# Gate logits from split parts, and logits and token turns moved between products of the gated stage

### What is the reference?

```python
# gated block: x is the attention's output, 4 x 576 x 512
h = gelu(x @ w_in)                       # 1024 columns
u, v = h[..., :512], h[..., 512:]
v_n = (v - mu) / sqrt(var + 1e-6) * g_ln
v_s = einsum('ts,bsd->btd', w_sg, v_n) + b_sg[None, :, None]
x2 = x + (u * v_s) @ w_out
# routing and experts: x2 is the input
logits = x2 @ w_gate                     # 8 columns
local_gate = sigmoid(x2 @ w_local)       # 1 column
# a token takes the previous token's expert where local_gate >= 0.5, else argmax(logits)
out = softmax(logits)[e] * (relu(x2 @ w1[e]) @ w2[e])
```

### What was edited?

It does five things. The gate weights are split once into a high and a low part that stand side by side in 18 columns (`wgate_hl`). x2 is split too: ScalarE writes its high part for each group of the projection, VectorE its low part. The logits of a half batch are then four FP32R products of 18 columns (high x2 by both parts of the weights) and four of nine columns (low x2 by the high part), and a product with a small constant matrix (`fold_gate`) turns them and adds the two sets of nine. Between batches, `tokens(b)` no longer follows `vees(b + 1)`: its pieces are called after the first groups of it, the logits after group 0, the turn of the logits after group 1, and one token turn after each of groups 1 to 5; ScalarE's copies are placed likewise. In the last batch the first half's logits are called before the projection's last group, an activation on ScalarE runs Exp once ahead of the logit copies, and the copies of turned tokens are issued after the routing's two exponentials. The experts' load semaphores are shared by places of the ring.

```diff
+        wgate_hl = sb("wgate_hl", [P, KT, 2 * (E + 1)], F32R)
+        fold_gate = sb("fold_gate", [2 * (E + 1), E + 1], F32)
...
-        logT = mb("logT", [E + 1, SP], F32)
+        logT = mb("logT", [2 * (E + 1), SP], F32)
...
 # ScalarE
+            def x2_highs(b):
+                for n in range(2 * KT):
+                    m, cols = n % KT, halves[n // KT]
+                    act.wait_ge(proj_out, 2 * KT * b + n + 1)
+                    nc.scalar.copy(high_x2(b, m, cols), x2T[:, m, cols]).then_inc(x2_high, 1)
...
+                def after(group):
+                    if group == 0:
+                        logits_copy(b, 0)
+                        logits_copy(b, 1)
+                        act.wait_ge(x2_stored, 16 * (FROM + 2 * b))
+                        stand_alone(act)
+                    if 0 <= group - 1 < ST:
+                        token_out(act, b, group - 1)
...
                 gated_high(b)
-                gelus(b + 1)
-                tokens_out(b)
+                x2_highs(b)
+                gelus(b + 1, tokens_out(b))
             gated_high(B - 1)
-            tokens_out(B - 1)
+            x2_highs(B - 1)
+            act.wait_ge(x2_high, 2 * KT * B)
+            nc.scalar.activation(exp_warm[:, :], high_x2(B - 1, 0, slice(0, 1)).bitcast(F32), ACT.Exp)
+            logits_copy(B - 1, 0)
+            logits_copy(B - 1, 1)
...
 # VectorE, in residuals(b), one group behind the residual sum
+            def x2_rest(b, n):
+                m, cols = n % KT, halves[n // KT]
+                dve.wait_ge(x2_high, 2 * KT * b + n + 1)
+                nc.vector.tensor_sub(x2T_l[:, m, cols], x2T[:, m, cols], high_x2(b, m, cols).bitcast(F32)).then_inc(x2_low, 1)
...
 # TensorE
+            def logits(b, n):
+                pe.wait_ge(x2_low, 2 * KT * b + KT * (n + 1))
+                if n == 0:
+                    pe.wait_ge(logits_left, FROM + b)
+                for kk in range(KT):
+                    nc.tensor.matmul(obank[0:2 * (E + 1), n, 0:HALF], wgate_hl[:, kk, :], high_x2(b, kk, halves[n]),
+                                     start=(kk == 0), stop=False)
+                for kk in range(KT):
+                    mm = nc.tensor.matmul(obank[0:E + 1, n, 0:HALF], wgate_hl[:, kk, 0:E + 1], x2T_l[:, kk, halves[n]],
+                                          start=False, stop=(kk == KT - 1))
+                mm.then_inc(logits_mm, 1)
...
-                    mm = nc.tensor.transpose(obank[:, 0, 16 * t:16 * t + E + 1], logT[:, P * t:P * (t + 1)],
-                                             ident[0:E + 1, 0:E + 1])
+                    mm = nc.tensor.matmul(obank[:, 0, 16 * t:16 * t + E + 1], logT[:, P * t:P * (t + 1)],
+                                          fold_gate[:, :], start=True, stop=True)
...
+            def tokens(b):
+                def after(group):
+                    if group == 0:
+                        logits(b, 0)
+                        logits(b, 1)
+                    if group == 1:
+                        turn_logits(b)
+                    if 0 <= group - 1 < ST:
+                        turn_token(b, group - 1)
+                return after
...
                 mix(b)
                 project(b)
-                vees(b + 1, b)
-                tokens(b)
+                vees(b + 1, b, between=tokens(b))
             mix(B - 1)
-            project(B - 1)
-            tokens(B - 1)
+            project(B - 1, between=lambda group: logits(B - 1, 0) if group == 2 * KT - 2 else None)
+            logits(B - 1, 1)
+            turn_token(B - 1, 0)
+            turn_logits(B - 1)
+            for m in range(1, ST):
+                turn_token(B - 1, m)
...
 # ScalarE, routing
             nc.scalar.activation(rexp[:, :, :], rdiff[:, :, :], ACT.Exp).then_inc(route_exp, 1)
+            act.wait_ge(x2_stored, 16 * (FROM + 2 * (B - 1)))
+            for m in range(ST):
+                token_out(act, B - 1, m)
```

More of the change, by code:

```diff
@@ L100, in moe_block @@
         raws.close()
+        same_place = ExitStack()
+        x2T_h = tensors(same_place)("x2T_h", [P, PAIRS, S], F32R)
+        same_place.close()
         xT = fb("xT", [P, PAIRS, S], F32)
@@ L153, in moe_block @@
         x2T = mb("x2T", [P, KT, S], F32)
+        x2T_l = vn_l[:, :, :].rearrange("p a n -> p (a n)")[:, 0:KT * S].rearrange("p (k n) -> p k n", k=KT)
+        exp_warm = mb("exp_warm", [P, 1], F32)
         x2 = mb("x2", [P, ST, DM], F32)
@@ L305, in moe_block @@
         proj_out = sem("proj_out")
+        gate_split = sem("gate_split")
+        x2_high = sem("x2_high")
+        x2_low = sem("x2_low")
         logits_mm = sem("logits_mm")
@@ L321, in moe_block @@
         slots_summed = sem("slots_summed")
-        expert_in = [sem(f"expert_in{e}") for e in range(E)]
+        expert_in = [sem(f"expert_in{u}") for u in range(LOWS)]
         experts_ready = sem("experts_ready")
@@ L951, in _ @@
                     pe.wait_ge(low_done, ST)
-        CONSTS = 6 + 9
+        CONSTS = 6 + 9 + 3
         MIX, PROJ, VEE, YOU = 0, 2 * KT, 4 * KT, 4 * KT + ST
@@ L992, in _, with high_x2, token_out @@
                 store_x2(b)
+        def high_x2(b, m, cols):
+            return x2T_h[:, bass.ds(b * KT + m, 1), cols].rearrange("p a n -> p (a n)")
+        def token_out(act, b, m):
+            r = rows_of[m]
+            act.wait_ge(x2_turned, ST * b + m + 1)
+            nc.scalar.copy(x2[0:r, m, :], tbank[0:r, m % 2, :]).then_inc(x2_out, 1)
         @block.scalar
@@ L1001, in x_high, with gelus @@
                     nc.scalar.copy(x_h[:, :, cols], xT[:, bass.ds(b * KT, KT), cols]).then_inc(xh_done, 1)
-            def gelus(b):
+            def gelus(b, between=lambda group: None):
                 for m in range(ST):
@@ L1006, in gelus @@
                     nc.scalar.activation(vn[:, m, :], sbank[:, (VEE + m) % 4, :], ACT.Gelu_apprx_tanh).then_inc(vu_out, 1)
+                    between(m)
                 for n in range(2 * KT):
@@ L1010, in gelus @@
                                          ACT.Gelu_apprx_tanh).then_inc(vu_out, 1)
+                    between(ST + n)
                     if n == 1:
@@ L1022, in gated_high, with logits_copy @@
                     nc.scalar.copy(g_h[:, n % KT, halves[n // KT]], uT[:, n % KT, halves[n // KT]]).then_inc(gh_done, 1)
-            def tokens_out(b):
[L1026 to L1034, removed]
+            def x2_highs(b):
[3 more added lines that the diff above has]
+                    nc.scalar.copy(high_x2(b, m, cols), x2T[:, m, cols]).then_inc(x2_high, 1)
+            def logits_copy(b, n):
+                act.wait_ge(logits_mm, 2 * b + n + 1)
+                nc.scalar.copy(logT[:, halves[n]], obank[0:2 * (E + 1), n, 0:HALF]).then_inc(logT_done, 1)
+            def tokens_out(b):
+                def after(group):
[7 more added lines that the diff above has]
+                return after
             act.sem_inc(x2_out, FROM)
             x_high(0)
+            act.wait_ge(misc_in, 48)
+            nc.scalar.copy(wgate_hl[:, :, 0:E + 1], wgate[:, :, :]).then_inc(gate_split, 1)
             gelus(0)
@@ L1113, in residuals @@
                                             ALU.add).then_inc(proj_out, 1)
+                    if n >= 1:
+                        x2_rest(b, n - 1)
+                x2_rest(b, 2 * KT - 1)
             def logits_out(b):
@@ L1125, in _ @@
             norms(0)
+            dve.wait_ge(gate_split, 1)
+            nc.vector.tensor_sub(wgate_hl[:, :, E + 1:2 * (E + 1)], wgate[:, :, :],
+                                 wgate_hl[:, :, 0:E + 1].bitcast(F32)).then_inc(gate_split, 1)
             with dve.Fori(0, B - 1) as b:
@@ L1151, in free, with vees @@
                     pe.wait_ge(what, value)
-            def vees(b, step, first=False):
+            def vees(b, step, first=False, between=lambda group: None):
                 for m in range(ST):
@@ L1174, in mix, with project @@
                                   slice(P * m, P * (m + 1)), halves[n // KT]).then_inc(mixed_mm, 1)
-            def project(b):
+            def project(b, between=lambda group: None):
                 for n in range(2 * KT):
@@ L1183, in project, with turn_token @@
                                   slice(P * m, P * (m + 1)), halves[n // KT]).then_inc(proj_mm, 1)
[L1185 to L1204, removed]
+                    between(n)
+            def logits(b, n):
[9 more added lines that the diff above has]
+                mm.then_inc(logits_mm, 1)
+            def turn_token(b, m):
+                pe.wait_ge(x2_out, FROM + ST * b + max(m - 1, 0))
+                r = rows_of[m]
+                if r < P:
+                    stand_alone(pe)
+                for kk in range(KT):
+                    mm = nc.tensor.transpose(tbank[0:r, m % 2, P * kk:P * (kk + 1)],
+                                             x2T[:, kk, P * m:P * m + r], ident[:, :])
+                mm.then_inc(x2_turned, 1)
             def turn_logits(b):
@@ L1218, in _ @@
```

(14 more changed lines are left out.)

### What did one profiled run look like?

One profiled execution on the slowest core, in us unless ns is written; L12 is line 12 of the kernel. 1 busy time (PEld: TensorE's weight loads), 2 busy tenths in 40 slices (PEclk: granted clock), 3 DMA queues, 4 the chain that ended last, 5 costly groups with the idle time before them and its releaser, 6 DMA issues.

```text
span 810.0 us, 15674 instructions
## 1 busy us (share of the span) xinstructions
PE 754.3 (93%) x5035; PEld 651.3 (80%) x5036; DVE 460.7 (57%) x1021; ACT 346.2 (43%) x750; POOL 200.0 (25%) x374
## 2 busy tenths in 40 slices
PE   4699999999799999999999987899999999999992
PEld 2589888888588998987988967688888888887772
DVE  7689999888526435425523547647364564554221
ACT  2477877787433044035134123344334434251110
POOL 4268888654400000000000002111212212212121
PEclk9999999999999999999999999899999999999997
DMA  6724323441000001001001039616345454301010
GB/s 161 231 64 93 89 67 77 93 91 35 17 0 1 2 1 59 0 0 58 0 0 58 2 130 357 246 46 238 108 174 173 166 193 167 120 28 53 18 52 12
DMA packets 80927, 70.45 MB, mean 87 GB/s; under 512 B 61353, under 2 KB 61353, under 8 KB 80843
## 3 DMA queue, kind: packets, MB, share of 16 engines
q1 hardware_dynamic: 76874, 58.52, 23.3%
q0 software_dynamic: 4000, 11.28, 4.1%
HBM read 59.72 MB, written 11.90 MB: 88 GB/s over the span
## 4 chain that ended last, share of the span: by engine, by line
PE 90%; DVE 4%; issue 2%; DMA 1%; ACT 1%; SPq 1%; POOL 0%; POOLq 0%; ACTq 0%; DVEq 0%
PE sbank L1143 28%; PE sbank L1745 11%; PE sbank L1747 10%; PE sbank L1746 10%; PE tbank L780 6%; PE sbank L809 4%; PE sbank L810 3%; PE obank L853 3%; PE obank L780 3%; PE obank L859 2%; PE obank L1191 2%; PE tbank L1730 1%; PE tbank L1770 1%; PE obank L1770 1%; PE obank L864 1%
## 5 line engine op out<-in xcount | busy, mean ns | idle before, releaser
L1541 POOL DMA_INDIRECT out_dram<-y,sid x25 | 25.3, 1011 | 217.0 <-DVE y L1706 213.9
L1530 POOL COPY gid<-slots 128x1 int32 (+1 forms) x25 | 7.3, 293 | 287.9 <-DVE slots L1420 278.0
L1745 PE MATMUL sbank<-w_high,xsT_h 128*128 x184 | 74.8, 406 | 1.9 <-DVE xsT_l L1670 1.7
L1245 DVE TENSOR_TENSOR w_low<-w_low,w_high (+1 forms) x64 | 74.0, 1219 | 0.4 <-ACT w_high L1610 0.4
L1746 PE MATMUL sbank<-w_high,xsT_l 128*128 x184 | 72.5, 394 | 0.0
L1747 PE MATMUL sbank<-w_low,xsT_h 128*128 x184 | 72.4, 394 | 0.0
L584 ACT ACTIVATE probs<-sbank,nmax 128x128 f32<-128x128 f32 (+3 forms) x128 | 67.4, 534 | 11.0 <-DVE nmax L687 10.8
L1745 PE MATMUL sbank<-w_high,hidT_h 128*128 x176 | 70.8, 402 | 0.2
L809 PE MATMUL sbank<-k,q 128*128 128x256 f32 (+1 forms) x192 | 68.7, 370 | 0.9 <-ACT probs L584 0.9
L1610 ACT CAST w_high<-w_low (+1 forms) x64 | 62.3, 1051 | 16.6 <-SPq L1499 16.6
L1747 PE MATMUL sbank<-w_low,hidT_h 128*128 x176 | 68.8, 391 | 0.0
(11 more groups left out here) (253 smaller groups left out, 1948.1 us busy)
## 6 DMA issues: line engine op xcount, KB each, us to landing
w_low<-in_moe_w_dram SPq DMA_DIRECT2D x16, 2048.0 KB, 13.8
k_raw<-in_k_dram SPq DMA_DIRECT2D x32, 128.0 KB, 2.5
q_raw<-in_q_dram SPq DMA_DIRECT2D x32, 128.0 KB, 2.5
v_raw<-in_v_dram SPq DMA_DIRECT2D x32, 128.0 KB, 2.3
x_dram<-x SPq DMA_DIRECT2D x4, 1024.0 KB, 4.4
win_raw<-in_moe_w_in_dram SPq DMA_DIRECT2D x1, 2048.0 KB, 8.9
wsg_raw<-in_moe_w_sg_dram SPq DMA_DIRECT2D x1, 1152.0 KB, 5.9
wout_raw<-in_moe_w_out_dram SPq DMA_DIRECT2D x1, 1024.0 KB, 11.3
```

The costliest lines, as they stand in the source:

```text
L1245: nc.vector.tensor_sub(w, w.bitcast(F32), piece(w_high, high_place, i).bitcast(F32)).then_inc(wlow_done, 1)
L1745: nc.tensor.matmul(dst, xh, wh, start=first, stop=False)
```

### How fast was the old version?

| what | value |
|---|---|
| time, median of 3 runs | 812.16 us (811.87 to 814.43) |
| span of the profiled execution | 810.0 us |
| TensorE busy | 754.3 us (93%) |
| VectorE busy | 460.7 us (57%) |
| ScalarE busy | 346.2 us (43%) |
| share of L1143 (split products) in the chain that ended last | 28% |
| share of L1191 (logit products) in that chain | 2% |

### What did the forecast say?

The prediction took TensorE to bound the kernel in the gated stage. A gain of 0.5 us per batch, 1.5 us in all, plus 0.3 us at the end made 1.8 us: 810.3 us, range 807.9 to 812.6.

### Did it help?

Slower: a run takes 1.2% more time than it did.

| | kernel before | changed kernel |
|---|---|---|
| time, median | 812.1 us (811.87 to 814.43, 4 runs) | 821.36 us (820.37 to 822.33, 4 runs) |
| ratio | | 1.0116, 95% interval 1.0098 to 1.0134 |
| span of the profiled execution | 810.0 us | 818.6 us |
| TensorE busy | 754.3 us | 756.3 us |

What follows compares the result with a forecast made beforehand.

Steps and rivals of the forecast that it cites:

- this wait: Ahead of mix in each of three batches: mix waits 1.9 us for the normalisation's tail, before only in the first.
- The sum per batch: Between batches: 7.61 us of old work less 5.2 of new work less 1.9 of waiting leaves 0.5 us gained per batch.
- Logits: Between batches: 16 FP32R products take 2.2 us in place of 8 FP32 products of 3.98 us.
- token turns: Between batches: they stay at 0.51 us each, 2.6 us for five, and the waits for copies go.
- The logit turns: Between batches: they stay at 0.41 us.
- The forecast's rival: Between batches: some ten extra FP32R/FP32 switches cost 0.15 us each, 1.5 us per batch, ending at 814.9; slower by over 0.3%: 0.08.
- The last batch: At the end: flags ready some 4 us earlier, but TensorE must finish token turns and 34 fillers first; 0.3 us gained.
- the end of the token turns: Last batch: turns ending near 475.5 plus fillers give 479.3, half the logits add 1.1: 480.0 to 480.4 against 480.45.

### Why was the prediction wrong?

**The main cause.** The change moved the work that stood ahead of each mix (logits, token turns and logit turns, 5.7 us in the changed kernel) away from where it hid the end of a normalisation, and TensorE then stood idle for 1.8 to 1.9 us before the mix in each of three batches. The forecast had this wait, and its size. The step that failed is its price: the forecast took the wait to cost its own length and put the clock behind it at nothing. In the trace the products behind it start every 0.24 us instead of 0.13 for 3.4 us, at a granted clock of 0.50 (1.2 GHz instead of 2.4; a half-clock stretch). That costs another 1.5 us each time: 64.5 us from mix to mix against 62.95 without. With 16 useless turns put into the waits the mix started at the same moment and the kernel took 815.6 us instead of 821.4: 5.8 of the 9.3 us lost. With the token turns themselves in the waits it took 811.5. And a pause of 2.1 to 2.3 us alone, put into the kernel before with nothing moved, took it from 812.0 to 819.0 us. The page "TensorE: Matmul & The Clock Gate" of the Trainium skill says in Part 1 that "the default state is throttled, and activity releases the throttle"; the two levels and the drop behind an idle wait agree with this trace (0.50 at 315.9 to 319.2 us, 1.00 after).

**The whole miss.** By the profiled spans it is 10.4 us, from 1.8 us less to 8.6 us more. The clock behind the three waits makes 4.5 us of it, the stretch from the first product to the last batch's mix, without that clock, 2.2, the last batch 2.2, and the later start of the gated stage 1.6; 0.1 us goes the other way at the end.

**The sum per batch, the clock aside.** The forecast was a gain of 0.5 us per batch: 7.61 us in which the old kernel ran logits and turns, less 5.2 of new work, less 1.9 of waiting. Without half-clock stretches it was nil: 62.95 us from mix to mix against 62.91. Logits (2.10 us for 2.2) and token turns (2.35 for 2.6) were sized right or too high. The logit turns were not: the forecast took the transposes' 0.41 us, but the fold (the product with `fold_gate` that turns the logits and adds their two parts) is a plain FP32 product, ten records for five products, and took 1.21 us. 7.61 - 2.10 - 1.21 - 2.35 - 1.9 = 0.05. With transposes again and the addition on VectorE the kernel (with the turns in the waits) fell from 811.5 to 809.4 us.

**The forecast's rival,** that switches between FP32R products and FP32 turns cost 0.15 us each, fell: that same sum closes within 0.1 us without them. It priced its loss at 1.5 us per batch, which happens to be what the clock costs, but its end, 814.9 us, was 6.5 us short. The placement itself was wrong: FP32 logits and turns, simply moved between the products, took 817.9 us.

**The last batch.** The change puts one half of the logits inside the projection and the copies of turned tokens behind the routing's exponentials. Forecast: 0.3 us gained, since filler turns in TensorE's queue hide the earlier flags. The flags did come earlier (8.9 us after the projection's end instead of 12.5) and the fillers did hide them (ready at 484.7 us, turned at 489.2), but the sign was wrong. Token copies behind the exponentials delayed the token turns, these the 34 fillers, and behind the idle waits of 1.5 and 1.3 us on the way stood another half-clock stretch, in the last turns and the fillers (4.87 us instead of 3.88). From the projection's end to the flag turns it took 13.4 us; with the same code and no such stretch 12.0, and in the old order, with the split logits, 11.3. With the old order at this place the changed kernel took 817.85 us instead of 821.4, and the version with the turns in the waits 809.1 instead of 811.5: the reordered end costs 2.4 to 3.5 us, of which 1.4 (first pair) and about 1.0 us (second pair) are clock by the profiles. The forecast had taken the end of the token turns from the old order (7.6 us behind the projection's end) and added the logits' half; it measured 8.9 us. In the first of these pairs 1.5 us may come from elsewhere, a half-clock stretch behind a middle wait that one profile had and the other had not.

**What stays open.** The attention stage, whose code the change doesn't touch, ended 1.57 us later in the changed kernel's profile. Nearly all of it (1.46 us) had arisen by 47 us, when the first attention output was written. The four profiles of the kernel before and of versions with its tensors start the gated stage at 219.0 to 220.6 us; the nine with the changed kernel's tensors at 219.5 to 221.7, eight of them at 220.5 or later. So there is scatter, and perhaps 1 us of it belongs to the change; no run separates the two. Why most waits of about 2 us bring the half clock and some don't isn't settled either. Of the waits between batches it was three of three in the changed kernel's profile, one of three with FP32 logits between the products, two of three with the old last batch, and one of two with the pause alone.

The pieces together (the split logits with the turns left in the wait, the addition on VectorE, the old order of the last batch) gave 807.05 us, 0.6% ahead of the kernel before. Fillers in the first wait as well gave 806.0, a further step that isn't shown. So what the change was after could be had without its placement.

### What carries over to other kernels?

Before work is moved off a place where it seems only to lengthen the busiest engine's line, ask what it hides there: a block that covers a dependent chain is worth its cover, and the part that should stay is as much of it as the wait is long. Price an idle wait of TensorE as its length plus what the clock does behind it (here 1.9 us and mostly another 1.5), and put useful work, or if there is none filler turns, into it. Fillers in a queue before a dependent step must be counted anew when the step's input is to come earlier, and a plain FP32 product that replaces a transpose has its own price (1.21 us for five against 0.41).

### What did the runs show of the hardware?

- An idle wait of TensorE of only 1.8 to 2.3 us, after some 60 us of dense products, was followed within 1.1 us by 3.4 us at 1.2 GHz in seven of eleven waits between batches (profiles of the changed kernel, of the one with FP32 logits between the products, of the one with the old last batch, and of the pause alone). In the profiles where turns or fillers filled these waits it never was.
- The wait of 1.9 to 2.4 us ahead of batch 0's mix, after 28 us of products, was followed by such a stretch, at the latest 1.4 us behind its end, in nine of the eleven profiles without fillers there (in the kernel before from 250.3 us), and in neither of the two with 16 filler turns in it.
- Five FP32 products with 18 rows and nine columns took 1.21 us, five transposes of the nine rows 0.41 us.
- FP32R logit products of 288 columns ran at 0.13 us each with 18 or nine columns of weights (0.53 us for four), and switches between them, FP32 turns and large products cost nothing that shows in the sum per batch.
